# Channel mix of a pooled attention kernel: a block's seven products in one run, then its four down parts in one run

### Which function is being tuned?

```python
def _attn_ref(q, k, v):                          # q, k, v: (4, 8, 1152, 64) f32
    q_pool = q.reshape(B, H, S // 2, 2, D).mean(axis=3)
    scores = scale * np.matmul(q_pool, k.transpose(0, 1, 3, 2))
    scores = scores - np.max(scores, axis=-1, keepdims=True)
    attn = np.exp(scores)
    attn = attn / (np.sum(attn, axis=-1, keepdims=True) + 1e-09)
    return np.matmul(attn, v)

def _moe_ref(x, g_ln, w_ch1, w_ch2):             # x: (4, 576, 512), w_ch1: (512, 2048), w_ch2: (2048, 512)
    mu = np.mean(x, axis=-1, keepdims=True)
    var = np.mean((x - mu) ** 2, axis=-1, keepdims=True)
    xn = (x - mu) / np.sqrt(var + 1e-06) * g_ln
    ch = np.maximum(xn @ w_ch1, 0.0) @ w_ch2
    return x + ch
```

### What does the change do?

TensorE runs all seven products of a unit and then that unit's own four down parts, in the order 0, 3, 1, 2; the last unit's down parts are put together separately. ScalarE and VectorE run the work in a new order that goes with it: the down weights' halves stand between the first sums, all four hidden blocks come before the next unit's weight forms, and at a part's border the outputs are added at the end of the part's last unit, not in the next one. The counts in the waits follow (`place`, `added_before`).

```diff
@@ -1314,10 +1314,27 @@
         BLOCK_AT = (2, 3, 4, 1)
 
 
+        BLOCK_ORDER = (0, 3, 1, 2)
+        TILE_ORDER = (3, 4, 5, 0, 1, 2)
+        LAST_ORDER = (3, 4, 0, 1, 2, 5)
         LAST_COLUMNS = ((CT - 1, slice(0, DM // 2)), (CT + 1, slice(DM // 2, DM)))
 
         def mid_made_by(u, what):
             return len(MADE) * (u - PLAIN) + MADE.index(what) + 1
+        def place(u, k):
+            return k if u < PLAIN else BLOCK_ORDER.index(k)
+        def added_before(tile):
+            part, kk = divmod(tile, CT)
+            return CT * part + (LAST_ORDER if part + 1 == PARTS else TILE_ORDER).index(kk)
 
         def turned_in(u):
 
@@ -1344,7 +1361,7 @@
 
             def send(tile):
                 c, t = tile // TILES, tile % TILES
-                sp.wait_ge(summed, tile + 1)
+                sp.wait_ge(summed, added_before(tile) + 1)
                 if t == MIX:
                     for s in range(2):
                         sp.dma_start(out[2 * c + s, MIX * 128:NQ, :],
@@ -1383,8 +1400,8 @@
                 if n < PARTS and p in (2, 3):
                     send_tokens(sp, n, 2 * p - 2)
                 if behind_border(u):
-                    sent += sum(send(CT * (u // FP - 1) + kk) for kk in range(CT))
-            sent += sum(send(CT * (PARTS - 1) + kk) for kk in range(CT))
+                    sent += sum(send(CT * (u // FP - 1) + kk) for kk in TILE_ORDER)
+            sent += sum(send(CT * (PARTS - 1) + kk) for kk in LAST_ORDER)
             sp.wait_ge(out_sent, sent)
 
         def mix_gpsimd(pool):
@@ -1451,13 +1468,14 @@
                 tokens = slice(kk * 128, (kk + 1) * 128)
                 for at, (a, b) in enumerate(((0, 0), (0, 1), (1, 0))):
                     last = nc.tensor.matmul(banks[:, k % 2 * (CT // 2) + kk], hT[:, k, a, tokens],
-                                            w2f[:, (2 * u + k // 2) % 4, b], start=p == 0 and k < 2 and at == 0,
-                                            stop=p == FP - 1 and k >= 2 and at == 2)
+                                            w2f[:, (2 * u + k // 2) % 4, b],
+                                            start=p == 0 and place(u, k) < 2 and at == 0,
+                                            stop=p == FP - 1 and place(u, k) >= 2 and at == 2)
                 return last
 
             def hidden_ready(u, k):
                 pe.wait_ge(w2_lo, 2 * u + k // 2 + 1)
-                pe.wait_ge(h_lo, 4 * u + k + 1)
+                pe.wait_ge(h_lo, 4 * u + place(u, k) + 1)
 
             def down(u, k):
                 hidden_ready(u, k)
@@ -1467,8 +1485,8 @@
                     pe.wait_ge(end_taken, PAIRS + 3)
                     pe.wait_ge(x_written, PAIRS)
                 for kk in range(CT // 2):
-                    if u and u % FP == 0 and k < 2:
-                        pe.wait_ge(summed, CT * (u // FP - 1) + k * (CT // 2) + kk + 1)
+                    if u and u % FP == 0 and place(u, k) < 2:
+                        pe.wait_ge(summed, added_before(CT * (u // FP - 1) + k % 2 * (CT // 2) + kk) + 1)
                     last = down_tile(u, k, kk)
                 last.then_inc(down_done, 1)
 
@@ -1479,30 +1497,30 @@
                     tensor_step(pe, "O", PAIRS - 1)
                     tensor_step(pe, "E", PAIRS + 2)
             for u in range(1, PLAIN):
+                for k in range(2):
+                    plain_product(u, k)
                 for k in range(4):
+                    down(u - 1, k)
+                for k in range(2, 4):
                     plain_product(u, k)
-                    down(u - 1, k)
+            for k in range(4):
+                down(PLAIN - 1, k)
             for u in range(PLAIN, UNITS):
-                product(u, 0)
-                down(u - 1, 0)
-                product(u, 1)
-                product(u, 2)
-                down(u - 1, 1)
-                product(u, 3)
-                product(u, 4)
-                down(u - 1, 2)
-                product(u, 5)
-                product(u, 6)
-                down(u - 1, 3)
+                for i in range(FORMS):
+                    product(u, i)
+                if u + 1 < UNITS:
+                    for k in BLOCK_ORDER:
+                        down(u, k)
             u = UNITS - 1
             down(u, 0)
+            for k in (3, 1):
+                hidden_ready(u, k)
+            for kk in range(CT // 2 - 1):
+                down_tile(u, 3, kk)
+                down_tile(u, 1, kk).then_inc(last_done, 1)
             hidden_ready(u, 2)
             for kk in range(CT // 2):
                 down_tile(u, 2, kk).then_inc(last_done, 1)
-            hidden_ready(u, 3)
-            for kk in range(CT // 2 - 1):
-                down_tile(u, 1, kk)
-                down_tile(u, 3, kk).then_inc(last_done, 1)
             for bank, cols in LAST_COLUMNS:
                 terms = [(k, a, b) for k in (1, 3) for a, b in ((0, 0), (0, 1), (1, 0))]
                 for at, (k, a, b) in enumerate(terms):
@@ -1526,7 +1544,7 @@
                     act.wait_ge(product_done, products_before(u) + k + 1)
                 else:
                     act.wait_ge(mid_made, mid_made_by(u, BLOCKS[k]))
-                wait(act, down_done, 4 * (u - 1) + k + 1)
+                wait(act, down_done, 4 * (u - 1) + k + 1 if u < PLAIN else 4 * u)
                 src = banks[:, 6 + k % 2, 0:CW] if u < PLAIN else mid[:, BLOCK_AT[k]]
                 nc.scalar.activation(hT[:, k, 0], src, ACT.Relu).then_inc(h_hi, 1)
 
@@ -1537,7 +1555,7 @@
                     act.wait_ge(pv_done, HALVES)
                     act.wait_ge(acc_ready, HALVES)
                 else:
-                    act.wait_ge(down_done, 4 * (u - 2) + 2 * i + 2)
+                    act.wait_ge(down_done, 4 * (u - 1))
                 nc.scalar.copy(w2f[:, m % 4, 0], w2_stage[:, i]).then_inc(w2_hi, 1)
 
             def next_hi(u, first, last):
@@ -1564,24 +1582,17 @@
                 first_copy(u)
                 if u == PLAIN:
                     tokens_hi(act, nc.scalar.copy, 0, T4)
-                next_hi(u, 0, 1)
                 if turns:
                     scale_tokens(*turns[0])
-                hidden_hi(u, 0)
-                next_hi(u, 1, 2)
-                next_hi(u, 2, 4)
                 second_hi(2 * u)
-                for i in forms_made_in(u)[:2]:
+                second_hi(2 * u + 1)
+                for k in BLOCK_ORDER:
+                    hidden_hi(u, k)
+                next_hi(u, 0, FORMS)
+                for i in forms_made_in(u):
                     tokens_hi(act, nc.scalar.copy, u // FP + 1, i)
-                hidden_hi(u, 1)
-                hidden_hi(u, 2)
                 if turns:
                     scale_tokens(*turns[1])
-                next_hi(u, 4, FORMS)
-                second_hi(2 * u + 1)
-                for i in forms_made_in(u)[2:]:
-                    tokens_hi(act, nc.scalar.copy, u // FP + 1, i)
-                hidden_hi(u, 3)
 
         def mix_vector(dve):
             def middle(u, what):
@@ -1599,7 +1610,7 @@
                                         ALU.add).then_inc(mid_made, 1)
 
             def hidden_lo(u, k):
-                dve.wait_ge(h_hi, 4 * u + k + 1)
+                dve.wait_ge(h_hi, 4 * u + place(u, k) + 1)
                 src = banks[:, 6 + k % 2, 0:CW] if u < PLAIN else mid[:, BLOCK_AT[k]]
                 nc.vector.scalar_tensor_tensor(out=hT[:, k, 1], in0=src, scalar=0.0, in1=hT[:, k, 0].bitcast(f32), op0=ALU.max,
                                                op1=ALU.subtract).then_inc(h_lo, 1)
@@ -1663,46 +1674,38 @@
                     moments_of(1)
                 next_tokens(u)
             for u in range(PLAIN, UNITS):
+                next_tokens_within(u)
                 middle(u, "V")
-                next_lo(u, 0, 1)
+                second_lo(2 * u)
                 middle(u, "11")
                 if u == PLAIN:
                     tokens_lo(nc.vector, dve, 0, T4)
-                if u % FP in (3, 4, 5):
-                    next_tokens_within(u)
-                next_lo(u, 1, 2)
+                else:
+                    second_lo(2 * u + 1)
+                middle(u, "V5")
                 hidden_lo(u, 0)
-                if u % FP == 2:
-                    next_tokens_within(u)
-                middle(u, "V5")
-                next_lo(u, 2, 3)
                 middle(u, "V7")
                 middle(u, "22")
-                next_lo(u, 3, 4)
-                second_lo(2 * u)
                 middle(u, "12")
+                hidden_lo(u, 3)
                 middle(u, "21")
                 hidden_lo(u, 1)
                 hidden_lo(u, 2)
+                if u == PLAIN:
+                    second_lo(2 * u + 1)
+                next_lo(u, 0, FORMS)
                 for i in forms_made_in(u):
                     tokens_lo(nc.vector, dve, u // FP + 1, i)
                 if T1 in forms_made_in(u):
                     for i in (T3, T4):
```

(19 more changed lines are left out.)

### What does the profiler show before the change?

The page is one execution under the profiler, slowest core; times in us unless marked ns, Lnnn a source line. Parts: engine busy times, 40 slices in busy tenths (PEclk is TensorE's granted clock), DMA queues, the critical chain, the costliest instruction groups (busy, mean ns, idle before and its releaser), DMA issues.

```text
span 785.4 us, 17104 instructions
## 1 busy us (share of the span) xinstructions
PE 775.5 (99%) x6333; PEld 647.5 (82%) x6333; DVE 637.3 (81%) x993; ACT 448.3 (57%) x1050; POOL 449.4 (57%) x357
## 2 busy tenths in 40 slices
PE   7999999999999999999999999999999999999998
PEld 5777777787778777777878999899989898999897
DVE  6887888888988889888787888988778888776655
ACT  4676668677778666787944455543355544333431
POOL 3799999999999999998794113311212431131100
PEclk9999999999999999999999999999999999999999
DMA  8676766686666776534412544123355121512212
GB/s 185 144 174 139 155 138 148 151 181 150 136 136 143 159 180 137 122 84 126 112 54 68 134 119 124 55 84 128 87 151 156 55 67 54 175 55 68 62 32 81
DMA packets 119122, 92.47 MB, mean 118 GB/s; under 512 B 78400, under 2 KB 100736, under 8 KB 115456
## 3 DMA queue, kind: packets, MB, share of 16 engines
q1 hardware_dynamic: 118880, 91.32, 47.2%
q10 hardware_dynamic: 160, 0.07, 0.0%
HBM read 78.09 MB, written 13.27 MB: 116 GB/s over the span
## 4 chain that ended last, share of the span: by engine, by line
PE 94%; DVE 4%; issue 1%; ACT 1%; DMA 1%; ACTq 0%; DVEq 0%
PE banks L1453 25%; PE banks L1442 21%; PE banks L839 17%; PE banks L828 15%; PE banks L772 5%; PE banks L826 4%; PE banks L1420 2%; PE banks L855 2%; DVE pm L1175 2%; PE banks L780 1%; DVE acc_end L1121 1%; DMA q_in_rows<-in_q_dram 1%; PE banks L790 0%; PE banks L805 0%; DVE kT L1150 0%
## 5 line engine op out<-in xcount | busy, mean ns | idle before, releaser
L670 POOL TENSOR_TENSOR acc<-acc,pT 128x576 f32<-128x576 f32 x160 | 235.1, 1470 | 23.5 <-POOL acc L670 0.4
L1031 ACT ACTIVATE pT<-banks 128x576 f32<-128x576 f32 x288 | 171.9, 660 | 75.9 <-PE banks L826 70.8
L1453 PE MATMUL banks<-w2f,hT 128*128 128x512 f32 x858 | 213.2, 393 | 0.0
L1453 PEld LDWEIGHTS banks<-w2f,hT 128*128 128x128 f32 x858 | 159.8, 188 | 29.2
L1175 DVE TENSOR_REDUCE pm<-banks 128x2 f32<-128x1024 f32 x128 | 153.5, 1222 | 37.0 <-PE banks L772 35.0
L828 PE MATMUL banks<-qT,kT 64*128 64x288 f32 x1728 | 163.0, 299 | 2.4 <-DVE pm L1175 1.1
L1531 ACT ACTIVATE hT<-mid 128x384 fp32r<-128x384 f32 x88 | 46.1, 524 | 180.5 <-DVE mid L1598 179.9
L828 PEld LDWEIGHTS banks<-qT,kT 64*128 64x128 f32 x1728 | 133.5, 184 | 17.9 <-DVE pm L1175 6.7
L839 PE MATMUL banks<-pT,vn 128*64 128x288 f32 x1152 | 145.9, 407 | 0.0
L447 POOL TENSOR_TENSOR w_sums<-w_stage 128x256 f32<-128x256 f32 x22 | 17.4, 793 | 222.4 <-DMA w_stage<-in_moe_w_ch_dram 222.4
L1598 DVE TENSOR_TENSOR mid<-banks,mid 128x384 f32<-128x384 f32 x154 | 85.5, 555 | 56.8 <-PE banks L1442 51.5
(11 more groups left out here) (133 smaller groups left out, 931.4 us busy)
## 6 DMA issues: line engine op xcount, KB each, us to landing
q_in_rows<-in_q_dram SPq DMA_DIRECT2D x56, 284.0 KB, 4.9
k_in_rows<-in_k_dram SPq DMA_DIRECT2D x56, 284.0 KB, 5.3
w_stage<-in_moe_w_ch_dram SPq DMA_DIRECT2D x24, 512.0 KB, 4.3
w_stage<-in_moe_w_ch_dram SPq DMA_DIRECT2D x48, 256.0 KB, 2.7
vn<-in_v_dram SPq DMA_DIRECT2D x16, 576.0 KB, 4.3
tokens<-xn SPq DMA_DIRECT2D x18, 256.0 KB, 2.6
token_sums<-tokens SPq DMA_DIRECT2D x72, 64.0 KB, 2.6
out_dram<-x SPq DMA_DIRECT2D x15, 256.0 KB, 3.5
```

The lines of the kernel that those rows point to most:

```text
L670: nc.gpsimd.tensor_tensor(total, pT[:, h % 2, 0] if kt == 1 else total, pT[:, h % 2, kt], ALU.add).then_inc(chained, 1)
L1031: nc.scalar.activation(pT[:, h % 2, kt], pair_banks("S", n)[:, :, 0:HW], ACT.Exp, scale=SCALE).then_inc(exp_done, 1)
L1453: last = nc.tensor.matmul(banks[:, k % 2 * (CT // 2) + kk], hT[:, k, a, tokens], w2f[:, (2 * u + k // 2) % 4, b], start=p == 0 and k < 2 a ...
```

### How long did it take before?

| | |
|---|---|
| time of the kernel, median of 3 runs | 787.16 us (787.14 to 787.38) |
| span of the profiled execution | 785.4 us |
| TensorE (PE) busy | 775.5 us, 99% |
| weight loads (PEld) busy | 647.5 us, 82% |
| VectorE (DVE) busy | 637.3 us, 81% |
| ScalarE (ACT) busy | 448.3 us, 57% |
| GpSimd (POOL) busy | 449.4 us, 57% |
| chain that ended last | PE 94%, DVE 4%, issue 1%, ACT 1%, DMA 1% |
| window 620 to 640 us | PE 20.00, PEld 17.93, DVE 18.18, ACT 7.31, POOL 5.03 us busy; granted clock 1.00 |

### What happened to the run time?

| | before | after |
|---|---|---|
| time, median (4 runs each) | 787.22 us | 804.55 us (804.26 to 804.71) |
| span of the profiled execution | 785.4 us | 802.9 us |
| TensorE busy | 99% | 97% |

What follows compares the result with a forecast made beforehand. The prediction took TensorE as the limit before the change and VectorE inside the run after it. Losses of 20 us (stall), 5 us (token scaling) and 1 us (borders) on the kernel before led to a stated 812 us, range 799 to 822.

Steps and rivals of the forecast that it cites:

- VectorE as a queue: Channel mix, inside the run: VectorE becomes the limit; eight instructions add to 4.8 us, so "22" is there at about 7.2 us.
- the 0.9 us a block: Stall before the seventh product, which could start at 6.3 us but waits for "22" until about 7.2 us.
- the term of 20 us: Channel mix: the seventh product's stall of some 0.9 us in each of 22 blocks, 20 us in all.
- The token scaling: Six blocks: ScalarE scales tokens for 1.28 us ahead of down weights VectorE waits for; 0.8 us each, 5 us.
- The border: At the two borders, output additions stand ahead of the next block's first sum; 1 us allowed.
- The strongest way to the other side: Channel mix: six of eight 0.2 us switches a block vanish, paying 1.2 us against 0.9; about 782 us; chance of faster 0.05.

### Why was the prediction right in direction and range, and too high in its middle?

**The outcome and its cause.** The change made the kernel 17.3 us slower (787.22 to 804.55 us). The main cause is one wait in each of 22 blocks: the seventh product goes into the PSUM bank of the fifth, which VectorE reads twice in a row, for two of its seven sums, named "V7" and "22". With only the sixth product as cover, 1.05 us, TensorE stands still for 0.5 us and then takes 1.14 us for the seventh product, not 1.05. Let "22" read the result of "V7" instead, so that the bank is free after one reading, and the kernel takes 792.33 us: 12.2 us come back, 0.56 us a block. (The sum "22" is then another one; the form serves to measure the wait.) The second cause is the token scaling that ScalarE does, in six blocks, ahead of the down weights' upper halves, which holds up VectorE and with it the fifth product; put behind them, it gives back 4.1 us. With both waits taken away the kernel takes 788.48 us, 1.3 us above the kernel before. So the two waits account for 16.1 of the 17.3 us.

**Where it was right.** The prediction held that TensorE has no gap to lose before the change, that the run takes away the cover of some 2.1 us that each down part gave, and that the seventh product then waits for "22". All three show: a block took 15.71 us without a wait, an ordinary one takes 16.15 after, and the wait lies ahead of the seventh product. With one down part put back ahead of it, in 19 blocks, 7.3 us came back although ScalarE and VectorE kept their new order. The measured time lies within 799 to 822 us.

**The step that failed: VectorE as a queue, and the 0.9 us a block that came of it.** The prediction held that VectorE becomes the limit inside the run. It added up the rows of eight VectorE instructions, 4.8 us from the second product's end on, and put the end of "22" at 7.2 us of the block (its own terms, 2.1, 0.2 and 4.8, make 7.1). In the trace "22" ends at 6.7 us: it starts at 692.17 and takes 0.57 us, in a block that began at 686.05. Two things were wrong.

- The rows were added as if each had to end before the next begins. The first sum starts at 688.36 and lasts 0.56 us, but the next instruction starts at 688.83, 0.47 us later; a lower half of 0.68 us is followed after 0.60. From the first sum's start to the end of "22" the eight take 4.4 us. "VectorE: DVE Perf Modes" in the Trainium skill says (section "The DRAIN you can't avoid") that the next operation waits until the pipeline is empty, and adds that one which is not held starts earlier; the trace agrees with the second, with 0.08 to 0.09 us.
- VectorE is no queue that falls behind. Its four sums up to "V7" start at 688.36, 689.43, 690.50 and 691.52, at the products' pace to within 0.06 us: the extra halves fit into the gaps. When the down weights' halves were taken out of the run altogether, VectorE idled 0.49 us between its sums, and in blocks not disturbed by late loads the seventh product still started 2.60 us after the fifth (2.62 with them). By the prediction's reckoning 1.4 us less work would have ended the stall. What is left is the fifth product's end, some 0.2 us until VectorE starts, two sums of 0.6 us, and 0.14 us until TensorE starts: about 1.55 us against 1.05 us of cover.

So the term of 20 us measured 12.2, and freeing VectorE would have been the wrong remedy for the ordinary blocks. The prediction had the right wait for a reason that does not hold; that the size came out within a factor of two is in part luck, since the queue as it was added up happened to end only 0.5 us behind the two sums that bind.

**The other terms.** The token scaling was priced at 0.8 us in six blocks, 5 us, and gave back 4.1; such a block falls from 16.78 to some 16.15 us, 0.6 us each. The border was given 1 us and costs nothing: the block that ends a part and the one that begins the next take 16.15 and 16.14 us, like any ordinary block. The terms of 20, 5 and 1 us add up to about 813 us, not 812. One cost was left out: in two blocks (units 6 and 14, 16.39 us) additions of GpSimd stretch a lower half of VectorE from 0.68 to 0.96 us, and the fifth and sixth product start late, by 0.24 us in all.

**The strongest way to the other side** was that each switch between products and down parts hides 0.2 us, which was to give about 782 us. (A gain of 0.3 us in 22 blocks, with the 5 and 1 us of the other terms left in, gives 786.6 us.) There is something in it, but much smaller: without the two waits an ordinary block takes 15.58 us against 15.71, with six switches fewer, so about 0.02 us for each. No run shows 0.2 us.

**What stays open.** Without the two waits 1.3 us remain. The 21 blocks ahead of the last take 329.7 us, as before (329.8): what the ordinary ones gain, the first block of this form (16.71 us) and four with GpSimd's additions (15.88 to 16.02 us) lose again. The last block with all that follows takes 19.34 us; before, without the four down parts of the block ahead that stood in it, it took 18.47. So some 0.9 us lie at the end and the rest ahead of the first block; no run took either away. With the down weights' halves made a block ahead the kernel became slower (817.27 us), because ScalarE waited 23.3 us for the loads in seven places; in the longest the trace shows the load held back by the order of SyncE's program, for the other six the cause is open.

### What carries over to other kernels?

Before work of one kind is drawn together into a run, ask for each buffer that is written twice in the run how long its last reader takes, from the end of the write to the signal back, and compare that with the work between the two writes. Interleaved work of another kind may be the cover for exactly that, even where switching kinds costs almost nothing. A chain of waits names the one that ended last; here two ended within 0.1 us of each other, and only taking one away told which one binds.

### What did the runs show of the hardware that was not expected?

- VectorE can start an instruction 0.08 to 0.09 us before the row of the one ahead ends (0.56 us rows, starts 0.47 us apart; 0.68 us rows, 0.60 apart). For such pairs the sum of row durations overstates the time by 13 to 19%. Where the next one waits for the end of the one ahead, as "22" does for "V7", there is no overlap: a row of 0.56 us, starts 0.65 us apart.
- GpSimd's additions stretch VectorE's instruction with two SBUF inputs from 0.68 us to as much as 1.12 us (0.87 us with one down part put back between the sixth and the seventh product, 1.12 us with both waits taken away), and leave one with an input in PSUM at 0.54 to 0.56. "SBUF — State Buffer" in the Trainium skill (section "Who interferes with whom") says that a VectorE instruction with two SBUF inputs contends with a GpSimd instruction that reads SBUF, and that one with at most one such input, outside the two-port modes, does not; the trace agrees on both.
- 36 matmuls of the down parts take 8.20 us in one run and four times 2.08 us in four groups. Over the whole block, with six switches of shape and weights fewer, 0.13 us are saved: a switch costs TensorE about 0.02 us.
